# Attention's loads on SyncE: a weights unit moved, two heads' bias rows and tails by one DMA

**Trace summary.** The page is one execution under the profiler, slowest core; times in us unless marked ns, Lnnn a source line. Parts: engine busy times, 40 slices in busy tenths (PEclk is TensorE's granted clock), DMA queues, the critical chain, the costliest instruction groups (busy, mean ns, idle before and its releaser), DMA issues. The chain is left out here.

```text
span 1074.3 us, 19204 instructions
## 1 busy us (share of the span) xinstructions
PE 1069.1 (100%) x6687; PEld 965.3 (90%) x6687; DVE 710.1 (66%) x1497; ACT 425.3 (40%) x984; POOL 361.3 (34%) x493
## 2 busy tenths in 40 slices
PE   9999999999999999999999999999999999999999
PEld 7778989989898998989899898989989899898997
DVE  7789876656465665646566564756656687586682
ACT  6998536234161423415142341514334434132220
POOL 3786604223040322304032240403214285154420
PEclk9999999999999999999999999999999999999999
DMA  8772211212111121111112111111211002102002
GB/s 190 193 172 71 60 40 40 61 40 59 40 39 39 39 59 39 59 39 39 40 38 59 39 59 39 39 40 38 59 43 57 24 23 74 40 21 77 22 1 88
DMA packets 93429, 60.04 MB, mean 56 GB/s; under 512 B 32928, under 2 KB 79776, under 8 KB 93376
## 3 DMA queue, kind: packets, MB, share of 16 engines
q1 hardware_dynamic: 92144, 59.02, 19.8%
q10 hardware_dynamic: 1232, 0.33, 0.2%
HBM read 56.94 MB, written 2.40 MB: 55 GB/s over the span
## 5 line engine op out<-in xcount | busy, mean ns | idle before, releaser
L782 POOL TENSOR_TENSOR hl<-kept_c,hh 128x320 fp32r<-128x320 f32 (+1 forms) x128 | 104.9, 820 | 525.0 <-ACT kept_c L983 525.0
L2042 PE MATMUL bank<-w2h,hh 128*128 128x512 f32 x680 | 266.2, 392 | 0.0
L2044 PE MATMUL bank<-w2h,hl 128*128 128x512 f32 x680 | 264.8, 389 | 0.0
L2043 PE MATMUL bank<-w2l,hh 128*128 128x512 f32 x680 | 264.8, 389 | 0.0
L1535 DVE SCALAR_TENSOR_TENSOR acc<-bank,P,acc 128x512 f32<-128x512 f32 x135 | 101.4, 751 | 196.0 <-PE bank L2044 196.0
L1894 PE MATMUL bank<-xh,w1h 128*128 128x320 f32 (+1 forms) x704 | 210.0, 298 | 0.7 <-DVE kept_c L1364 0.7
L1364 DVE TENSOR_TENSOR kept_c<-bank,kept_c 128x256 f32<-128x256 f32 (+1 forms) x440 | 184.1, 454 | 39.0 <-PE bank L1896 35.0
L1896 PE MATMUL bank<-xh,w1l 128*128 128x320 f32 (+1 forms) x704 | 208.3, 296 | 0.0
L1895 PE MATMUL bank<-xl,w1h 128*128 128x320 f32 (+1 forms) x704 | 208.3, 296 | 0.0
L981 ACT ACTIVATE hh<-kept_c 128x256 fp32r<-128x256 f32 (+1 forms) x256 | 113.2, 443 | 156.6 <-DVE kept_c L1364 156.6
L881 ACT ACTIVATE kept_one<-bank 128x256 f32<-128x256 f32 (+1 forms) x88 | 34.8, 395 | 322.6 <-PE bank L1896 322.5
(11 more groups left out here) (162 smaller groups left out, 1434.3 us busy)
## 6 DMA issues: line engine op xcount, KB each, us to landing
raw<-in_moe_w SPq DMA_DIRECT2D x32, 512.0 KB, 3.6
raw<-in_moe_w SPq DMA_DIRECT2D x32, 256.0 KB, 2.8
raw<-in_moe_w SPq DMA_DIRECT2D x64, 128.0 KB, 2.7
bias<-cum_dram SPq DMA_DIRECT2D x14, 256.0 KB, 3.8
raw<-in_moe_w_a SPq DMA_DIRECT2D x12, 256.0 KB, 2.9
raw<-in_moe_w_b SPq DMA_DIRECT2D x24, 128.0 KB, 3.0
raw<-in_moe_w_out SPq DMA_DIRECT2D x6, 512.0 KB, 3.7
bias_tail<-cum_dram SPq DMA_DIRECT2D x16, 144.0 KB, 4.3
```

The costliest lines, as they stand in the source:

```text
L782: pool.tensor_tensor(hl[:, 3 - place, columns(b, s)], src[:, 0:width(s)], hh[:, place, columns(b, s)].bitcast(F32), ALU.subtract).then_inc ...
L2042: pe.matmul(bank, hh[:, place, at], w2h[:, place, :], start=(nth == 0), stop=False)
L2043: pe.matmul(bank, hh[:, place, at], w2l[:, place, :], start=False, stop=False)
L2044: ins = pe.matmul(bank, hl[:, 3 - place, at], w2h[:, place, :], start=False, stop=(nth == 3))
```

**Starting point.**

- median of 3 runs: 1075.63 us (1075.61 to 1076.52)
- span of the profiled execution: 1074.3 us
- PE busy: 1069.1 us (100%)
- DVE busy: 710.1 us (66%)
- ACT busy: 425.3 us (40%)
- POOL busy: 361.3 us (34%)
- hardware DMA queue of the loads: 92144 packets, 59.02 MB, 19.8% of 16 engines' span
- bias rows and tails: 14 loads of 256 KB, 12 of 64 KB, 16 of 144 KB

**Reference program.**

```python
# attention: q, k, v (2, 8, 576, 64), s (2, 8, 576)
scores = scale * np.matmul(q, k.transpose(0, 1, 3, 2))
cum = np.cumsum(np.maximum(s, 0.0), axis=-1)
bias = -(cum[:, :, :, None] - cum[:, :, None, :])
scores = np.where(causal, -1000000000.0, scores + np.minimum(bias, 0.0))
attn = softmax(scores)                     # eps 1e-9 in the divisor
x = (attn @ v).transpose(0, 2, 1, 3).reshape(1152, 512)
# experts: w1 (8, 512, 1024), w2 (8, 1024, 512); P from 8 Sinkhorn rounds
for e in range(E):
    out += P[:, e:e + 1] * (np.maximum(x @ w1[e], 0.0) @ w2[e])
# product: w_a, w_b (512, 1536), w_out (1536, 512)
x = ((out @ w_a) * (out @ w_b)) @ w_out
```

**Change tried.** For the pairs 0, 2, 4 and 6 (buffer `bias_0`, whose two rows lie side by side) one DMA carries the rows of both heads; pair 0's rows don't come this way. For all pairs one DMA carries both tails. The second weights unit is issued after the values of pair 6 (in turn 5 of the loop) and not ahead of the bias rows of pair 5 (in turn 3). The counts in the waits follow.

```diff
     def loads_of_bias(p):
-        return 4 * (p // 2) + 2 * (p % 2)
+        return 2 * (p // 2) if p % 2 == 0 else 4 * (p // 2) + 2
...
         def load_rows(p):
             z = p % 2
+            if z == 0:
+                rows = cum_ap[2 * p:2 * p + 2, :].rearrange("(o r) s -> o r s", o=1)
+                for first, n in ((FIRST_KEYS, MAIN), (0, PART)):
+                    sp.dma_start(bias_0[:, :, first:first + n],
+                                 rows[:, :, 0:n].broadcast_to([PART, 2, n])).then_inc(bias_loaded[z], DMA)
+                return
...
         def load_tails(p):
             z = p % 2
-            for r in range(2):
-                sp.dma_start(bias_tail[z][r * TAIL:(r + 1) * TAIL, :],
-                             cum_ap[2 * p + r:2 * p + r + 1, :].broadcast_to([TAIL, S])).then_inc(tail_loaded[z], DMA)
+            sp.dma_start(bias_tail[z][:, :],
+                         cum_ap[2 * p:2 * p + 2, :].rearrange("r (o s) -> r o s", o=1).broadcast_to([2, TAIL, S])
+                         ).then_inc(tail_loaded[z], DMA)
...
-            if p in (1, 3):
-                load_unit(p // 2, p // 2, w1f[0, :, :, 0, p // 2, :], w1f[0, :, :, 1, p // 2, :])
+            if p == 1:
+                load_unit(0, 0, w1f[0, :, :, 0, 0, :], w1f[0, :, :, 1, 0, :])
...
             if p + 2 < PAIRS:
                 load_bias(p + 2)
             if p + 1 < PAIRS:
                 load_v(p + 1)
+            if p == 5:
+                load_unit(1, 1, w1f[0, :, :, 0, 1, :], w1f[0, :, :, 1, 1, :])
...
-            pool.wait_ge(tail_loaded[z], DMA * 2 * (p // 2 + 1))
+            pool.wait_ge(tail_loaded[z], DMA * (p // 2 + 1))
...
-                dve.wait_ge(tail_loaded[z], DMA * 2)
+                dve.wait_ge(tail_loaded[z], DMA)
```

**Effect.** Run time went up by 2.9%.

Median 1106.99 us (1105.14 to 1108.1, 5 runs) against 1076.12 us (1075.61 to 1076.52, 5 runs) before: ratio 1.0286, 95% interval 1.0275 to 1.0297. The change costs 31 us; 1075.0 us with a range of 1072.9 to 1076.9 had been forecast.

The account below looks back on a forecast made before the run. The prediction took TensorE, hardly waiting in attention, as the bound, so SyncE's saved issue time would bring only half a microsecond to one at the end: 1075.6 - 0.6 = 1075.0 us, range 1072.9 to 1076.9.

Parts of the forecast that it names:

- TensorE sets the pace in attention and hardly waits: Attention to about 100 us: TensorE has 10.00, 9.98 and 9.81 us of work in three ten-microsecond stretches, 0.21 us visible idle.
- The merged loads save SyncE some 7 us of issue, with no bytes less: SyncE's queue: merged tail loads of eight pairs save 4.5 us of issue, merged row loads of three even pairs 2.8 us.
- Rows reach GpSimd earlier, which is worth half a microsecond to one: GpSimd's row waits: 5.26 us released about 0.6 us earlier, 0.83 us disappears, 1.23 us shrinks; end gain 0.5 to 1 us.
- The moved weights unit lands just in time for GpSimd at 80.5 us: Second weights unit: issued behind pair 6's values at 75 to 77 us, lands at about 80, mixed at 80.52 us.
- The way to slower that was named: Unit lands 2 to 3 us late, TensorE waits for last pair's tail queries: 1078 us; slower by over 0.2% given 0.09.

**Why the prediction was wrong.**

**The main cause.** The single tail DMA has a source with a leading dimension of two (2 x 64 x 576), and it ran on two of the 16 DMA engines. With this edit alone the kernel before took 1102.5 us against 1076.1 us. With two tail DMAs put back into the changed kernel it took 1076.0 us. With one DMA of the same 288 KB whose source has 128 as its leading dimension (the second head then gets the first head's gates, so that part of the computation is left out) it took 1075.8 us. Two things show the engines. A DMA with 64 or 128 in front closes with 16 packets; eight of the new one in place of sixteen old ones made 240 = 16 x 16 - 8 x 2 packets fewer, so each closes with 2. And in the trace's packet records the 128 packets of a pair's tails were in flight two at a time for 81% of their 5.9 to 7.1 us, where they took 1.8 to 3.6 us before.

The Trainium skill states this rule (DMA: Bandwidth & Descriptors, "Why a DMA increments its semaphore by 16 and not by 1"): a DMA is split over the largest number of engines, up to 16, that divides the slowest dimension (other than one of size 1) of both its patterns, and for a DMA that SyncE issues only these engines post to the semaphore. By that rule the destination's 128 partitions and the source's 2 give two engines, and a source of 4 x 16 over 64 partitions gives four. The packets agree in both forms, against 92144 in the kernel before: 91904 with eight DMAs closing with two in place of sixteen closing with 16, and 91952 with sixteen closing with four.

**How it became time.** The first tail DMA was issued at 8.83 us, and its last data packet ended at 17.35 us. VectorE, waiting for it, went on at 18.10 us:

```profile
18.10 0.46 DVE L1302 CUSTOM_DVE_ANT_0 scores_tail<-bank,bias_tail 128x288 f32<-128x288 f32 x1 [3.27 <-DMA bias_tail<-cum_dram]
```

That is 9.3 us after the issue, where a tail DMA of half the size had landed in 4.3 us in the median before, and one of 288 KB with 128 in front lands in 5.4 us. Loads that use all 16 engines need those two as well, and their share there stands behind the tails: of the 256 data packets of the first pair of bias rows, issued 0.6 us earlier than before, 224 (14 of 16 shares) had ended by 14.64 us, and the other 32 (two of 16) ended from 17.34 to 18.64 us. So GpSimd waited 9.63 us for those rows and not 5.26 us. SyncE's issues slowed too: the three loads of a pair's values, issued behind a tail, took 5.2 to 10.5 us of issue together, 1.7 to 2.6 us before, and 1.5 to 2.3 us behind the DMA with 128 in front. What holds an issue there no view shows. The next pair's queries came late, and TensorE waited 11.4 us for them in five pieces.

**Then the clock.** In the changed kernel's windows of 2 us, TensorE did nothing from 17 to 19 us, and the granted clock of the next two windows was 0.56 and 0.58, so for most of each it was at the lower level (1.2 GHz in place of 2.4):

```profile
15.00:17.00 2.00, 0.93 (x12) 0.72 (x12) 0.00 (x0) 2.00 (x8) 0.00 (x0) 1.00 0.30 85
17.00:19.00 2.00, 0.00 (x0) 0.00 (x0) 0.76 (x3) 0.28 (x1) 0.00 (x0) 1.00 0.58 147
19.00:21.00 2.00, 1.71 (x8) 1.28 (x9) 1.11 (x8) 0.87 (x2) 1.71 (x4) 0.56 0.36 80
21.00:23.00 2.00, 2.00 (x13) 2.00 (x12) 1.57 (x7) 0.00 (x0) 2.00 (x6) 0.58 0.99 257
23.00:25.00 2.00, 1.86 (x16) 1.30 (x14) 0.94 (x3) 1.88 (x6) 0.29 (x1) 1.00 0.43 118
```

Over the whole execution the mean clock was 0.992 where it had been 1.000, and the same 6687 matmuls were busy for 1077.5 us and not 1069.1 us: 8.4 us. With 22.4 us of added visible idle that is the 30.8 us between the spans. Not every stop was followed by the lower level: after stops of 3.4, 4.4 and 3.5 us, and after one of 2.15 us, the clock fell, and after stops of 1.93, 2.31 and 2.60 us, up to 100 us, it stayed at 1.00.

**Point by point.**

- TensorE sets the pace in attention and hardly waits: right for the kernel before (0 to 0.19 us idle in each of three stretches of 10 us; ScalarE, put at 9 us and more in each, has 8.97 us in the third, which changes nothing), but it said nothing of how far the loads could slip. A pair's period is about 10.5 us, and one late load per pair was enough.
- The merged loads save SyncE some 7 us of issue, with no bytes less: the tail's own issue did get shorter, 0.53 us for a pair's tails in place of 1.12 us. This was the step that failed, by what it left out: it priced a DMA by its issue and its bytes, and took its spread over the engines for unchanged. The time to land was put at no change, without a reason. The runs showed 5.9 to 7.1 us in transfer for a pair's tails in place of 1.8 to 3.6 us, and 26.4 us on the kernel from this alone.
- Rows reach GpSimd earlier, which is worth half a microsecond to one: missed. The first rows came 4.2 us later (masked at 19.29 us, before at 15.07 us). Even with 128 in front of the one tail DMA and all issues saved the kernel measured 1075.8 us against 1076.1 us, a ratio of 0.9996 (0.9987 to 1.0006): no gain that can be told from zero.
- The moved weights unit lands just in time for GpSimd at 80.5 us: right by itself. With the tails in two DMAs GpSimd started on it at 79.8 us without a wait. The way to slower that was named, a unit 2 to 3 us late and a time of 1078 us, did happen, but as a consequence: behind the slowed queue GpSimd waited 6.0 us for it and TensorE 3.5 us for the tail queries behind the mixing. With the unit put back in its old place and all else changed, the kernel took 1101.8 us and not 1107.0 us. So 5 us of the loss is this coupling, and 26 us the tails alone.
- The merged rows of even pairs have the 128 partitions as leading dimension and kept 16 closing packets (with only the tails put back the kernel has 92048 packets, 6 x 16 fewer than 92144). They cost nothing: that kernel took 1076.0 us.

**What to carry to other kernels.**

When two DMAs are joined into one, look at the leading dimension of both sides before counting saved issues: here a leading 2 put 288 KB on two engines, and the loads issued close behind it came late. The forms with the 128 partitions in front, or the 64 of one head, lost nothing; where the source cannot be written so, two DMAs were the cheaper form (1076.0 us against 1107.0 us). In a profile the signs are fewer packets at equal bytes, issues that grow to several microseconds right behind the changed one, and a DMA share that falls while engines wait for loads.

**What had not been expected of the hardware.**

None of this stood in the prediction.

- A source written 4 x 16 x 576 in place of 64 x 576, with the same bytes in the same DMAs, cost 11.0 us (1087.14 against 1076.14 us). The broadcast dimensions were not joined again on the way to the chip, as the 91952 packets show. This was foreseen only when the change itself had been measured.
- Two busy DMA engines can hold a kernel back while the mean over all 16 looks easy: the 288 KB of a pair's tails took 6.3 us in the median on two engines, by estimate from these two numbers 23 GB/s for each, while from 20 to 80 us the mean busy share of the 16 was 0.44 to 0.59.
- Stops of TensorE of a few microseconds can cost more than themselves: after some of them the granted clock fell to half, and that made 8.4 of the 31 us.
- Issues on SyncE's queue can take long with no wait for an engine in its view: two loads of values took 7.58 us to issue, against 1.14 us before.
